# Moving the q and k loads of the next pair but one from the end of a turn to behind the placements of k

### What does this kernel compute?

```python
scale = 1.0 / np.sqrt(D)
q_bits = (np.einsum('bhsd,dk->bhsk', q, proj) > 0).astype(np.int64)
k_bits = (np.einsum('bhsd,dk->bhsk', k, proj) > 0).astype(np.int64)
...
mask = q_bucket[:, :, :, None] == k_bucket[:, :, None, :]
scores = scale * np.matmul(q, k.transpose(0, 1, 3, 2))
scores = np.where(mask, scores, -1000000000.0)
scores = scores - np.max(scores, axis=-1, keepdims=True)
attn = np.exp(scores)
attn = attn / (np.sum(attn, axis=-1, keepdims=True) + 1e-09)
return np.matmul(attn, v).astype(np.float32)
```

### What was edited?

The function that placed k and the bits of q is cut in two. In a pair's turn SyncE now issues, after the placements of k's parts and before those of the q bits, the loads of q and k for the next pair but one; they were issued at the end of the turn, behind the moves of c = 10 and the fill. In the prologue the loads of pair 1 are issued ahead of the placements of pair 0's bits instead of behind them. No wait is added or removed.

```diff
             def place_k(n, pair):
                 sp.wait_ge(k_split, pair + 1)
                 place(n, ((k_hh, 0, k_pair_h), (k_hh, D, k_pair_h), (k_lm, 0, k_pair_l)))
+
+            def place_q_bits(n, pair):
                 sp.wait_ge(bits_ready, 2 * pair + 2)
                 place_bits(n, q_hm, bits, 0)
...
             place_q(0, 0)
             place_k(0, 0)
+            load_all(1)
+            place_q_bits(0, 0)
             place_k_bits(0, 0)
-            load_all(1)
             sp.wait_ge(const_ready, 1)
...
                     moves(4)
                     if onward:
                         place_k(1 - r, pair)
+                        if not (isinstance(m, int) and 2 * m + r + 2 >= PAIRS):
+
+                            load_all(2 * m + (r + 2))
+                        place_q_bits(1 - r, pair)
                     moves(7)
                     if onward:
                         place_k_bits(1 - r, pair)
                     moves(10)
                     fill(m, r)
-                    if onward and not (isinstance(m, int) and 2 * m + r + 2 >= PAIRS):
-
-                        load_all(2 * m + (r + 2))
```

### What does the profiler show before the change?

The page is one execution under the profiler, slowest core; times in us unless marked ns, Lnnn a source line. Parts: engine busy times, 40 slices in busy tenths (PEclk is TensorE's granted clock), DMA queues, the critical chain, the costliest instruction groups (busy, mean ns, idle before and its releaser), DMA issues.

```text
span 968.8 us, 13766 instructions
## 1 busy us (share of the span) xinstructions
PE 842.5 (87%) x4600; PEld 772.3 (80%) x4600; DVE 530.0 (55%) x1007; ACT 426.2 (44%) x814; POOL 319.8 (33%) x385
## 2 busy tenths in 40 slices
PE   1869788797799979999999999049999999999994
PEld 1869678697698758888888887039999999999983
DVE  1768577586597695544454444414545645545520
ACT  0657476575587524444444443113433433433310
POOL 6646647648555380000000000360224123132231
PEclk9989898898899989999999999559999999999997
DMA  5665755755653543222332220455547456465120
GB/s 155 169 183 140 188 157 123 214 177 116 201 154 95 192 154 107 87 91 84 98 98 88 88 87 12 174 209 164 166 146 214 152 167 190 144 209 168 42 75 25
DMA packets 60040, 133.34 MB, mean 138 GB/s; under 512 B 9400, under 2 KB 12728, under 8 KB 59984
## 3 DMA queue, kind: packets, MB, share of 16 engines
q1 hardware_dynamic: 52016, 114.20, 39.8%
q0 software_dynamic: 7680, 18.18, 5.7%
q10 hardware_dynamic: 288, 0.25, 0.1%
HBM read 80.87 MB, written 27.40 MB: 112 GB/s over the span
## 4 chain that ended last, share of the span: by engine, by line
PE 74%; issue 8%; POOL 7%; DVE 5%; DMA 2%; ACT 2%; SPq 2%; POOLq 0%; ACTq 0%; DVEq 0%
PE banks L1038 66%; PE banks L1075 4%; POOL q_pair_l L654 1%; PE banks L1280 1%; PE banks L1267 1%; DVE wi_l L1384 1%; SPq L428 1%; ACT probs L853 1%; DVE g_l L1384 1%; DMA xs<-x_sorted 1%; POOL o_sum L710 1%; POOL q_raw L644 1%; POOL q_pair_h L650 1%; DVE pT_l L1384 1%; POOL x_sorted L786 1%
## 5 line engine op out<-in xcount | busy, mean ns | idle before, releaser
L1038 PE MATMUL banks<-xT_h,experts 128*128 128x400 f32 x512 | 144.2, 346 | 1.2 <-DVE xT_l L1384 1.2
L1038 PE MATMUL banks<-hT_h,experts 128*128 128x400 f32 x448 | 120.1, 349 | 0.0
L803 POOL DMA_INDIRECT out_dram<-y_sb,put_at x32 | 41.4, 1293 | 202.7 <-DVE y_sb L1696 152.3
L1423 DVE TENSOR_SCALAR_CACHE_REDUCE probs<-banks 128x768 f32<-128x768 f32 x96 | 91.9, 957 | 26.5 <-PE banks L1038 23.7
L853 ACT ACTIVATE probs<-probs,neg_max 128x768 f32<-128x768 f32 x96 | 90.8, 946 | 26.1 <-DVE probs L1423 25.5
L862 ACT CAST pT_h<-banks 128x384 fp32r<-128x384 f32 x192 | 83.5, 483 | 42.3 <-PE banks L1075 41.9
L1384 DVE SCALAR_TENSOR_TENSOR pT_l<-banks,pT_h 128x384 fp32r<-128x384 f32 x192 | 97.3, 548 | 4.3 <-ACT pT_h L862 3.9
L1038 PEld LDWEIGHTS banks<-xT_h,experts 128*128 128x128 f32 x512 | 96.1, 190 | 1.6 <-DVE xT_l L1384 1.5
L786 POOL DMA_INDIRECT x_sorted<-x_all,sl_lo x12 | 12.1, 1006 | 256.6 <-DVE sl_hi L1624 253.3
L983 ACT ACTIVATE hT_h<-banks 128x400 fp32r<-128x400 f32 x56 | 28.3, 506 | 151.2 <-PE banks L1038 151.2
L1075 PE MATMUL banks<-ident,probs 128*128 128x128 f32 x576 | 83.9, 284 | 12.3 <-DVE pT_l L1384 12.1
(11 more groups left out here) (202 smaller groups left out, 1867.6 us busy)
## 6 DMA issues: line engine op xcount, KB each, us to landing
stage_all<-in_moe_w_dram SPq DMA_DIRECT2D x56, 512.0 KB, 3.7
wi_raw<-in_moe_w_in_dram SPq DMA_DIRECT2D x48, 256.0 KB, 2.8
wo_raw<-in_moe_w_out_dram SPq DMA_DIRECT2D x48, 256.0 KB, 2.6
x_sorted<-empty_row SPq DMA_DIRECT2D x7, 1548.0 KB, 6.7
xs<-x_sorted SPq DMA_DIRECT2D x16, 403.1 KB
k_hh<-k_pair_h SPq DMA_DIRECT2D x32, 192.0 KB
stage_all<-in_moe_w_dram SPq DMA_DIRECT2D x4, 1024.0 KB, 6.3
q_raw<-in_q_dram SPq DMA_DIRECT2D x8, 384.0 KB, 8.3
```

What stands on the lines that cost most here:

```text
L803: return nc.gpsimd.indirect_dma_start(out=out, out_offset=bass.IndirectOffsetOnAxis(ap=at, axis=0), in_=src, in_offset=None, bounds_check= ...
L1038: ins = mm(o, lhsT, rhs, start=first and n == 0, stop=last and n == len(pairs) - 1)
L1423: nc.vector.tensor_scalar(probs[i].rearrange("p (h n) -> p h n", h=2), banks[:, g % 2 * 2:g % 2 * 2 + 2, 0:HALF], MASKED, None, ALU.min, A ...
```

### What were the times without the change?

| | before |
|---|---|
| median of 3 runs | 970.77 us (970.03 to 973.98) |
| profiled execution, its time | 970.77 us |
| profiled execution, its span | 968.8 us |
| PE busy | 842.5 us (87%) |
| PEld busy | 772.3 us (80%) |
| DVE busy | 530.0 us (55%) |
| ACT busy | 426.2 us (44%) |
| POOL busy | 319.8 us (33%) |
| q_raw load, issue to landing (median of 8) | 8.3 us |
| POOL idle until q_raw has landed | 61.5 us in 7 waits |

### What was predicted before the run?

The prediction took TensorE, idle 6.9 us a turn behind GpSimd's wait for q, to bound the attention turns: 37.6 to 29.3 us, 8.3 us times 6 = 50; 970.8 - 50 + 1 = 922 us, range 912 to 942.

### Did it help?

The edit saved 5.3% of the run time.

| | before | after |
|---|---|---|
| median | 972.38 us (4 runs, 970.03 to 977.12) | 920.87 us (4 runs, 919.91 to 922.67) |
| profiled execution, its span | 968.8 us | 918.9 us |
| ratio after to before | | 0.9467, 95% interval 0.9425 to 0.9508 |
| PE busy | 842.5 us (87%) | 830.1 us (90%) |
| POOL busy | 319.8 us (33%) | 321.3 us (35%) |

What follows compares the result with a forecast made beforehand.

Steps and rivals of the forecast that it cites:

- The main cause: Attention turn, 37.6 us: GpSimd stands 9.73 us before scaling q; the diagonals TensorE wants stand behind that.
- the load was late because of what stood before it: Turn's end: q load issued behind all placements, moves and zero fill, at 207.45 us, landing at 215.8.
- all of GpSimd's wait goes and TensorE gets back its 6.9 us of idle time: Each turn: GpSimd's 9.73 us wait goes; TensorE regains 5.17 us for diag_l and 1.75 us for the chain through VectorE.
- What is gained beyond the idle time: Each turn: besides 6.9 us idle, some slow matmuls go; new turn 29.3 us, 8.3 us less.
- The slow matmuls: TensorE after each standstill, granted clock 0.91: 188 matmuls would take 27.5 us against 30.71 busy.
- The prologue's cost: First pair: load now ahead of the bits' placements may cost TensorE's start about 1 us.
- The sum: Whole kernel: 8.3 us a turn, times 6 = 50 us; 970.8 - 50 + 1 = 922 us.
- The way to a slower kernel: 768 KB of loads delay q and k bits; seven turns each lose 1.5 us net, about 981 us; slower: 0.02.

### Why was the prediction right, and where its terms were off?

**The main cause.** In every turn GpSimd, which works in program order, stood some 10 us before q's scaling until the q load had landed; the diagonals, which TensorE multiplies by, and the small den_eps operation, on which VectorE's reciprocal and then TensorE wait, stood behind it. With the loads issued 11.2 us ahead of GpSimd's need, its wait for q over the whole kernel went from 61.5 to 0.6 us, and a turn from 37.95 to 28.59 us, six times: 56.2 us. With only the k load issued early, GpSimd still waited 63.5 us and the kernel took 974.25 us, as before (971.49 us alongside); so it was not the traffic in the queue at the turn's change. With GpSimd's work on q and k put behind the diagonals and den_eps, and the load as late as ever, it took 948.34 us against 972.21: 24 us of the loss came from the order in GpSimd alone. The rest stayed, because TensorE then stood 23.0 us, in seven waits, for the split q and k themselves.

**That the load was late because of what stood before it** was right. The prediction put it behind the moves, the placements and the fill. With the loads still at the turn's end but ahead of the 1.9 MB fill, q landed 3.6 us after its issue instead of 8.3 us, and the kernel took 927.68 us. The Trainium skill, "DMA: Bandwidth & Descriptors", section "Queues, rings and completion order", says that each DMA engine takes the descriptors of a ring in ring order; by that rule a load waits for the fill issued before it, and these two landing times agree.

**That all of GpSimd's wait goes and TensorE gets back its 6.9 us of idle time** was right. After the change TensorE has no wait for diag_l left and 0.8 us for VectorE's pT_l in the whole stage. The 6.9 us were read in one turn; over the six turns the mean was 37.95 - 30.84 = 7.1 us.

**What is gained beyond the idle time** was there, and was put too low. The prediction took 29.3 us for the new turn, a saving of 8.3 us; it came out at 28.59 us, a saving of 9.36 us. The 29.3 us were 27.5 us of matmuls and 1.8 us of waits, and both parts were off. The waits were to come because VectorE (26.22 us) and the transfers (22.9 us) come close to the turn. They did not: TensorE was busy 28.67 of 28.67 us, with VectorE at 26.14 us and a DMA share of 0.80. The matmuls alone take 28.56 us, 1.1 us more than was set: the 27.5 us were 188 matmuls at 19.0/130 = 0.146 us, a mean read in the last turn, which has no hashes, while a whole turn has 189 at 28.67/189 = 0.152 us. So here too one error covered most of the other.

The slow matmuls were the other part of the gain: TensorE's busy time in a turn fell from 30.84 to 28.56 us, 2.3 us, beside the 7.1 us of idle time. The windows of the kernel before, behind the standstill (start and end; length, busy us and instructions of PE, PEld, DVE, ACT and POOL; granted clock, DMA share, GB/s):

```profile
224.40:226.00 1.60, 1.57 (x7) 1.57 (x8) 1.60 (x4) 1.38 (x4) 1.60 (x2) 0.50 0.92 202
226.00:228.00 2.00, 2.00 (x9) 2.00 (x9) 1.11 (x3) 1.41 (x3) 1.84 (x5) 0.66 0.24 57
228.00:230.00 2.00, 2.00 (x16) 1.96 (x15) 1.58 (x3) 0.49 (x2) 1.92 (x3) 1.00 0.85 192
```

After a pause of 5.17 us, two matmuls and a pause of 1.75 us the granted clock stood at 0.50 (1.2 of 2.4 GHz), and it was 1.00 again in the window from 228 us on; in the first window 7 matmul records fit into 1.6 us, in the last 16 into 2.0 us. The Trainium skill, "TensorE: Matmul & The Clock Gate", Part 1, says that the gate knows two levels and that an idle TensorE falls to the lower one; by that rule a standstill can be paid twice, and these windows agree: 0.91 in the turns before, 1.00 in the turns after the change.

**The prologue's cost** was foreseen in kind and too small in size: about 1 us was set, and 2.85 us were measured. The loads of pair 1 now stand ahead of the placements of the bits, and the first scores start at 28.47 instead of 25.94 us. With the prologue's loads put back behind the bits, and those of the turns left early, that start was at 25.98 us again and the kernel took 916.38 us.

**A loss behind the attention was not in the sum.** In the two profiled executions the expert stages, from the first matmul of the dense layers to the end of the span, take 653.7 us before and 657.1 us after. TensorE's waits in the first of them for wi_l, g_h and g_l sum to 5.8 us before and 9.0 us after, which is most of the 3.4 us:

```profile
PE banks L1042 <- ACT g_h L922: 5.0, 2, 3.3
PE banks L1042 <- DVE wi_l L1388: 4.0, 2, 2.9
```

The other kernels have the same code there. In one profile each, the stages take 653.5 to 653.6 us in three of them (the prologue put back; q alone early; both loads late but ahead of the fill) and 657.1 and 657.5 us in two (GpSimd's order changed; k alone early). The first of these two moves no load at all, so the loss is not tied to the early loads. Executions of one kernel can differ by as much: the one with the prologue put back took 913.95, 914.51, 918.25 and 918.52 us. What sets it was not tried and stays open.

**The sum.** The turns gave 56.2 us where 50 were set, the prologue took 2.85 instead of 1, and the expert stages 3.4 in these two profiles, which was not foreseen. 56.2 - 2.85 - 3.4 = 50.0 us: the mechanism was the predicted one, but that 922 us came so near to 920.87 us is luck, since terms that were too small on either side cancelled.

**The way to a slower kernel**, bits landing too late behind 768 KB of loads, did not come about in the turns: TensorE's only wait for the placed bits is that in the prologue, 8.6 us against 6.1 before.

### What carries over to other kernels?

A load into a single buffer is judged by two times: when the buffer is free, and what stands ahead of it in the queue. Issue it as soon as the first allows, or at least ahead of bulk transfers that nobody waits for; here issuing both loads just ahead of the fill gave 79% of what the early loads give in the turns. When an engine with a fixed order waits for data, look for everything behind that wait, the small operations too: with q early and k late, the wait for k, 5.0 us a turn, cost 4.9 us through a den_eps operation of 0.24 us, the slower clock behind it included.

### What did the runs show that I had not expected?

I had reckoned that GpSimd could stand 4.7 us before TensorE noticed. The five kernels in which GpSimd works in the order of before give the length of its wait per turn, from the totals without the first pair's 2.5 us, against what the turn takes over 28.59 us:

| kernel | GpSimd's wait for q or k, us a turn | turn over 28.59 us |
|---|---|---|
| both loads early | 0.0 | 0.0 |
| both late, ahead of the fill | 3.8 (q) | 2.2 |
| q early, k late | 5.0 (k) | 4.9 |
| before | 9.8 (q) | 9.4 |
| k early, q late | 10.2 (q) | 10.1 |

The slack is 1.6 us in the second row and next to nothing in the rows below. TensorE's idle time alone is less than GpSimd's wait in each of three rows: 1.7 of 3.8 us, 3.1 of 5.0 and 7.1 of 9.8 a turn. The slower clock takes back what is left: with q early and k late it was 0.90 or 0.95 in five of the six turns.

In one turn a short pause did the same. In the kernel with both loads late but ahead of the fill, TensorE paused once a turn, 2.0 us at most. In five of the six turns the granted clock stayed at 1.00, after a pause of 1.98 us too; in one it fell, behind a pause of 1.73 us with TensorE busy before it (that turn, one of the others, and four stretches around the pause):

```profile
70.06:102.08 32.02, 30.29 (x190) 29.16 (x189) 26.18 (x59) 23.83 (x55) 24.82 (x37) 0.95 0.78 208
133.06:163.82 30.76, 29.03 (x190) 27.76 (x189) 26.15 (x59) 23.93 (x55) 23.49 (x35) 1.00 0.75 207
92.00:94.00 2.00, 2.00 (x15) 2.00 (x14) 1.06 (x3) 1.08 (x4) 2.00 (x3) 1.00 0.96 290
94.60:96.30 1.70, 0.00 (x0) 0.00 (x0) 0.71 (x3) 0.91 (x2) 1.53 (x3) 1.00 1.09 174
97.60:99.60 2.00, 2.00 (x8) 2.00 (x8) 1.39 (x3) 1.40 (x3) 1.84 (x4) 0.50 1.04 238
101.00:103.00 2.00, 2.00 (x16) 1.97 (x15) 1.78 (x5) 1.21 (x3) 1.27 (x3) 1.00 0.96 227
```

That turn took 32.02 us, 1.0 to 1.9 us more than the others.
